# The query tile that two attention heads share: low parts of the queries in one tile, and a copied tile of high keys

**Profile.** How to read it: one execution, slowest core, us unless ns; L and a number is a source line. 1 busy time by engine, 2 the same in 40 slices (tenths; PEclk the granted TensorE clock), 3 DMA queues, 4 the chain that set the end, 5 groups by cost and what they waited for, 6 DMA issues and landing times.

```text
span 1232.0 us, 20089 instructions
## 1 busy us (share of the span) xinstructions
PE 1222.2 (99%) x7649; PEld 1127.6 (92%) x7649; DVE 810.5 (66%) x1722; ACT 589.2 (48%) x1228; POOL 663.3 (54%) x547
## 2 busy tenths in 40 slices
PE   8999999999999999999999999999999999999999
PEld 7999999999999899999989989999998998998998
DVE  7999999986877236776476375375375376476444
ACT  7999999844444244444353243243243243243221
POOL 6688888728976485554254254264264254254220
DMA  6777777401111421222221221221221221222112
GB/s 169 114 122 120 128 121 121 96 18 35 53 52 52 137 87 35 85 69 68 57 83 52 68 86 52 69 86 52 69 86 52 69 79 59 69 69 69 52 35 94
DMA packets 98832, 95.26 MB, mean 77 GB/s; under 512 B 14512, under 2 KB 73200, under 8 KB 98736
## 3 DMA queue, kind: packets, MB, share of 16 engines
q1 hardware_dynamic: 98416, 93.63, 30.8%
q10 hardware_dynamic: 320, 0.34, 0.1%
HBM read 88.47 MB, written 2.40 MB: 74 GB/s over the span
## 4 chain that ended last, share of the span: by engine, by line
PE 93%; ACT 5%; issue 1%; DVE 0%; DMA 0%; ACTq 0%
PE bank L1330 15%; PE bank L1332 14%; PE bank L1331 14%; PE bank L1572 11%; PE bank L1573 11%; PE bank L1574 11%; PE bank L1210 5%; PE bank L1183 4%; PE bank L1223 3%; PE bank L1224 3%; ACT probs L1686 2%; ACT pT_hi L1600 2%; PE bank L1296 1%; PE bank L1298 1%; PE bank L1297 1%; ACT k_st L1625 1%
## 5 line engine op out<-in xcount | busy, mean ns | idle before, releaser
L2275 DVE TENSOR_TENSOR c<-bank,c 128x256 f32<-128x256 f32 (+1 forms) x448 | 197.3, 456 | 281.8 <-PE bank L1332 275.3
L1114 POOL TENSOR_TENSOR w_lo<-w_raw,w_hi 128x512 fp32r<-128x512 f32 x128 | 163.7, 1300 | 287.9 <-ACT w_hi L1600 287.9
L1573 PE MATMUL bank<-w_lo,h_hi 128*128 128x512 f32 x578 | 225.2, 390 | 0.0
L1572 PE MATMUL bank<-w_hi,h_hi 128*128 128x512 f32 x578 | 225.1, 390 | 0.0
L1574 PE MATMUL bank<-w_hi,h_lo 128*128 128x512 f32 x578 | 224.4, 388 | 0.0
L1885 ACT ACTIVATE h_hi<-c 128x256 fp32r<-128x256 f32 (+1 forms) x256 | 112.5, 445 | 160.4 <-DVE c L2275 160.1
L1574 PEld LDWEIGHTS bank<-w_hi,h_lo 128*128 128x128 f32 x578 | 108.5, 188 | 22.9
L1600 ACT ACTIVATE c<-bank 128x256 f32<-128x256 f32 (+1 forms) x64 | 26.3, 410 | 214.9 <-PE bank L1332 214.9
L1572 PEld LDWEIGHTS bank<-w_hi,h_hi 128*128 128x128 f32 x578 | 108.6, 188 | 20.8
L1573 PEld LDWEIGHTS bank<-w_lo,h_hi 128*128 128x128 f32 x578 | 108.6, 188 | 20.0
L2038 DVE TENSOR_REDUCE part_min<-bank 128x1 f32<-128x288 f32 (+2 forms) x216 | 108.6, 552 | 21.1 <-PE bank L1224 19.5
(11 more groups left out here) (224 smaller groups left out, 3192.3 us busy)
## 6 DMA issues: line engine op xcount, KB each, us to landing
w_raw<-in_moe_w SPq DMA_DIRECT2D x64, 512.0 KB, 3.6
w_raw<-in_moe_w SPq DMA_DIRECT2D x64, 256.0 KB, 3.1
q_raw<-in_q SPq DMA_DIRECT2D x30, 288.0 KB, 4.8
k_raw<-in_k SPq DMA_DIRECT2D x30, 288.0 KB, 9.1
v_raw<-in_v SPq DMA_DIRECT2D x16, 288.0 KB
wo_raw<-in_moe_w_out SPq DMA_DIRECT2D x12, 384.0 KB, 3.4
gv_raw<-in_moe_w_gate SPq DMA_DIRECT2D x12, 256.0 KB, 3.0
gv_raw<-in_moe_w_val SPq DMA_DIRECT2D x12, 256.0 KB, 3.4
```

The source lines that it names most:

```text
L1114: ins = nc.gpsimd.tensor_tensor(w2_lo[:, u % 2, c], w2_raw[:, c], f32(w2_hi[:, u % 2, c]), ALU.subtract)
L1572: nc.tensor.matmul(dst, hh, wh, start=(first and c == 0), stop=False)
L1573: nc.tensor.matmul(dst, hh, wl, start=False, stop=False)
L2275: nc.vector.tensor_tensor(dst[:, 0:w], bank[:, (u + b) % 3, 0:w], other[:, 0:w], ALU.add).then_inc(done, 1)
```

**Timings so far.**

| what | value |
|---|---|
| median of 3 runs | 1233.84 us |
| profiled execution, its span | 1233.8 us, 1232.0 us |
| busy share of the span: PE, DVE, ACT, POOL | 99%, 66%, 48%, 54% |
| 128.00 to 162.00 us: PE, DVE, ACT, POOL busy of 34.00 | 33.56, 31.24, 31.18, 28.39 us |
| DMA share and rate, 124.34 to 154.68 us (30.34 us, one pair) | 0.73, 123 GB/s |
| DMA, 126 to 139.7 us | 2.20 MB, mean 160 GB/s |

**Task.**

```python
q_pool = q.reshape(B, H, S // factor, factor, D).mean(axis=3)
scores = scale * np.matmul(q_pool, k.transpose(0, 1, 3, 2))
scores = scores - np.max(scores, axis=-1, keepdims=True)
attn = np.exp(scores)
attn = attn / (np.sum(attn, axis=-1, keepdims=True) + 1e-09)
return np.matmul(attn, v).astype(np.float32)
# then x = (sigmoid(x @ w_gate) * (x @ w_val)) @ w_out
# and out = sum over e of P[:, e] * (relu(x @ w1[e]) @ w2[e])
```

**Modification.** The second head of a pair now has its halves swapped (high keys below, low keys above), so that the low queries of both heads fit in one tile `q_lo` without overlap. For pairs 1 to 7 a tile `k_both` gets the high keys of both heads by two copies within SBUF, and the common tile runs two passes with `q_hi` and one with `q_lo` on `k_both`. The first pair keeps four passes, with low queries of the common tile padded with zeros in `k_both`, which VectorE and GpSimd write. The copies are issued at the end of the pair before. `rows_of(a)` is 64 partitions from `64*a`.

```diff
-            q_lo = pair("q_lo", [PARTS, QT * PARTS], F32R)
+            q_lo, = allocate(s, [("q_lo", [PARTS, 2 * QLEN], F32R)])
...
+                ("split_scale", [PARTS, 4], F32),
+                ("k_both", [PARTS, SEQ], F32R)])
...
         def q_there(h):
-            return q_lo_done[h > 0], h if h else len(FIRST_QPIECES)
+            return q_lo_done[h > 0], h if h else len(FIRST_QPIECES) + 1
...
+            def load_both(p):
+                h = 2 * p
+                sp.wait_ge(k_hi_done, 2 * (h + 1))
+                sp.wait_ge(s_ready, 3 * (PAIR * (p - 1) + COMMON + 1))
+                for a in range(2):
+                    rows = rows_of(1 - a)
+                    sp.dma_start(f32(k_both[rows]), f32(k_st[(h + a) % KRING][rows])).then_inc(both_loaded, 16)
...
                 if h < LAST:
+                    load_both(p + 1)
                     sp.wait_ge(v_split, h + 2)
                     load_v(h + 2)
...
             def k_lo_part(h, piece):
                 st, raw = k_of(h, piece)
-                nc.gpsimd.tensor_tensor(st[rows_of(0)], raw[rows_of(0)], f32(st[rows_of(0)]),
-                                        ALU.subtract).then_inc(k_lo_done[1], 1)
+                rows = rows_of(h % 2)
+                nc.gpsimd.tensor_tensor(st[rows], raw[rows], f32(st[rows]), ALU.subtract).then_inc(k_lo_done[1], 1)
...
                 if p >= 1:
+                    pool.wait_ge(*((v_split, h) if p == 1 else (x_done, p - 1)))
                     split_k(h + 1)
...
             def score(pair, i, j):
-                heads = (0, 1) if i == COMMON else (int(i > COMMON),)
-                for a in heads:
+                keys = slice(SCORE_KEYS[j], SCORE_KEYS[j + 1])
+                low = slice(i * PARTS, (i + 1) * PARTS)
+
+                def high(a, start):
                     t = i - COMMON * a
-                    qs = slice(t * PARTS, (t + 1) * PARTS)
-                    ks = k_st[(2 * pair + a) % KRING][:, SCORE_KEYS[j]:SCORE_KEYS[j + 1]]
-                    nc.tensor.matmul(scores(j), q_hi[a][:, qs], ks, start=(a == heads[0]), stop=False)
-                    mm = nc.tensor.matmul(scores(j), q_lo[a][:, qs], ks, start=False, stop=(a == heads[-1]))
+                    ks = k_st[(2 * pair + a) % KRING][:, keys]
+                    nc.tensor.matmul(scores(j), q_hi[a][:, t * PARTS:(t + 1) * PARTS], ks, start=start, stop=False)
+                    return ks
+
+                if i != COMMON:
+                    ks = high(int(i > COMMON), True)
+                    mm = nc.tensor.matmul(scores(j), q_lo[:, low], ks, start=False, stop=True)
+                elif pair == 0:
+                    ks = high(0, True)
+                    nc.tensor.matmul(scores(j), k_both[:, 0:PARTS], ks, start=False, stop=False)
+                    ks = high(1, False)
+                    mm = nc.tensor.matmul(scores(j), k_both[:, PARTS:2 * PARTS], ks, start=False, stop=True)
+                else:
+                    for a in range(2):
+                        high(a, a == 0)
+                    mm = nc.tensor.matmul(scores(j), q_lo[:, low], k_both[:, keys], start=False, stop=True)
                 mm.then_inc(s_ready, 1)
...
+                if i == COMMON and pair >= 1:
+                    pe.wait_ge(both_loaded, 32 * pair)
...
+            def first_common_lo():
+                dve.wait_ge(const_done, 7)
+                dve.wait_ge(q_hi_done, 1)
+                at = (rows_of(1), slice(COMMON * PARTS, QLEN))
+                lo_part(k_both[rows_of(1), 0:DIM], q_sum[0][at], q_hi[0][at], q_lo_done[0])
```

More of the change, by code:

```diff
@@ L180, in build @@
             o_all = allocate(s, [(f"o_all{n}", [PARTS, QLEN], F32) for n in range(ORING)])
-            o_other, r_rows, part_min, nmax, den, rcol, split_scale = allocate(s, [
+            o_other, r_rows, part_min, nmax, den, rcol, split_scale, k_both = allocate(s, [
                 ("o_other", [PARTS, QLEN], F32),
@@ L187, in build @@
                 ("rcol", [PARTS, 2, QT], F32),
-                ("split_scale", [PARTS, 2], F32)])
+                ("split_scale", [PARTS, 4], F32),
+                ("k_both", [PARTS, SEQ], F32R)])
         with ExitStack() as s:
@@ L305, in build @@
         const_done = sem("const_done")
-        eps_set = sem("eps_set")
+        both_loaded = sem("both_loaded")
         scale_set = sem("scale_set")
@@ L499, in k_of, with k_scale, q_scale, q_lo_of @@
             return k_st[h % KRING][:, k0:k1], k_raw[h % 2][:, k0:k1]
+        def k_scale(h):
+            return split_scale[:, 2 * (h % 2):2 * (h % 2) + 1]
+        def q_scale(h):
+            return split_scale[:, 2 * (h % 2) + 1:2 * (h % 2) + 2]
+        def q_lo_of(a, rows):
+            return q_lo[rows_of(rows), a * QLEN:(a + 1) * QLEN]
         def q_cols(a):
@@ L876, in _ @@
             for a, pad in enumerate((slice(QLEN, QT * PARTS), slice(0, DIM))):
-                nc.gpsimd.memset(f32(q_lo[a][:]), 0.0).then_inc(const_done, 1)
+                nc.gpsimd.memset(f32(q_lo[:, a * QLEN:(a + 1) * QLEN]), 0.0).then_inc(const_done, 1)
                 nc.gpsimd.memset(f32(q_hi[a][:, pad]), 0.0).then_inc(const_done, 1)
-            pool.wait_ge(const_done, 6)
+            nc.gpsimd.memset(f32(k_both[:, 0:2 * PARTS]), 0.0).then_inc(const_done, 1)
+            pool.wait_ge(const_done, 7)
             def sum_q(h):
@@ L890, in q_lo_part @@
                 a = h % 2
-                at = (rows_of(1), q_cols(a))
+                rows = 1 - a
                 pool.wait_ge(*((q_hi_done, h + 1) if h < 2 else (q_hi_late_done, h - 1)))
-                nc.gpsimd.tensor_tensor(q_lo[a][at], q_sum[a][rows_of(1)], f32(q_hi[a][at]),
+                if h == 1:
+                    at = (rows_of(rows), slice(0, DIM))
+                    nc.gpsimd.tensor_tensor(k_both[rows_of(rows), PARTS + DIM:2 * PARTS], q_sum[a][at],
+                                            f32(q_hi[a][rows_of(rows), DIM:2 * DIM]), ALU.subtract)
+                nc.gpsimd.tensor_tensor(q_lo_of(a, rows), q_sum[a][rows_of(rows)], f32(q_hi[a][rows_of(rows), q_cols(a)]),
                                         ALU.subtract).then_inc(q_lo_done[1], 1)
@@ L903, in q_hi_late @@
                 nc.gpsimd.tensor_tensor(q_hi[a][:, q_cols(a)], q_sum[a][:],
-                                        split_scale[:, 1:2].to_broadcast([PARTS, QLEN]),
+                                        q_scale(h).to_broadcast([PARTS, QLEN]),
                                         ALU.mult).then_inc(q_hi_late_done, 1)
@@ L921, in split_second_k @@
                     pool.wait_ge(k_loaded[1], k_loads(1))
-                    pool.wait_ge(scale_set, 4)
-                    nc.gpsimd.tensor_tensor(st, raw, split_scale[:, 0:1].to_broadcast([PARTS, st.shape[1]]),
+                    pool.wait_ge(scale_set, 5)
+                    nc.gpsimd.tensor_tensor(st, raw, k_scale(1).to_broadcast([PARTS, st.shape[1]]),
                                             ALU.mult).then_inc(k_second_hi_done, 1)
@@ L994, in pair_of_heads @@
                     split_second_k(1)
+                    pool.wait_ge(*k_there(1, 2))
                 split_v(h, 0)
@@ L1612, in q_scaled @@
                 return nc.scalar.activation(q_hi[h % 2][:, at], q_sum[h % 2][:, cols], ACT.Copy,
-                                            scale=split_scale[:, 1:2])
+                                            scale=q_scale(h))
             def k_hi_part(h, piece):
@@ L1625, in k_hi_part @@
                     nc.scalar.activation(st, raw, ACT.Copy,
-                                         scale=split_scale[:, 0:1]).then_inc(k_hi_done if h else k_first_hi_done, 1)
+                                         scale=k_scale(h)).then_inc(k_hi_done if h else k_first_hi_done, 1)
             def p_hi(g, j):
@@ L1985, in first_q_lo @@
                     dve.wait_ge(q_hi_done, 1)
-                lo_part(q_lo[0][at], q_sum[0][at], q_hi[0][at], q_lo_done[0])
+                lo_part(q_lo[at], q_sum[0][at], q_hi[0][at], q_lo_done[0])
+            def first_common_lo():
[3 more added lines that the diff above has]
+                lo_part(k_both[rows_of(1), 0:DIM], q_sum[0][at], q_hi[0][at], q_lo_done[0])
             def split_first_k(piece):
@@ L2046, in tile @@
                     p_lo(g - 2, 2)
+                if g == 1:
+                    first_common_lo()
                 if g < 2:
@@ L2063, in _ @@
                 for n, scale in enumerate(scales):
[L2064 to L2067, removed]
+                    at = slice(0, 4, 3) if n == 0 else slice(1, 3)
+                    nc.vector.memset(split_scale[rows_of(a), at], scale).then_inc(scale_set, 1)
+            nc.vector.memset(sums[:, :, 2], EPS).then_inc(scale_set, 1)
+            dve.wait_ge(scale_set, 5)
             dve.wait_ge(q_begin_loaded[0], 32)
```

**Forecast.** TensorE was taken to set the pace around the common tile. Saving 3.7 us in seven pairs, less perhaps 0.2 us at the start, gave 1230.3 us; 0.7 us given back for key waits made 1231.0 us, range 1229.3 to 1238.0 us.

**Outcome.** New time over old: 1.0079, so slower.

The changed kernel took 1243.62 us (median of 6 runs, 1239.97 to 1245.70) against 1233.78 us for the one before (6 runs, 1233.17 to 1234.36): a ratio of 1.0079, 95% interval 1.0068 to 1.0090. It is slower by 9.8 us, where 1231.0 us and a range up to 1238.0 us had been forecast.

What follows compares the result with a forecast made beforehand.

Steps and rivals of the forecast that it cites:

- The gain: Common tile on TensorE: one pass over 384 and one over 288 keys fewer, 0.53 us a pair, 3.7 us in all.
- the slack of the key load: Load queue: some 2.7 us remain before ScalarE takes the next even head's keys; the later issue nearly uses them up.
- the delay of the issue: Load queue: the next even head's key load is issued about 2.4 us later, behind the two waiting copies.
- the landing: Next even head's key load, before the change: issued at 127.72 us, took up to 8.8 us, there by about 137 us.
- The 0.7 us given back: ScalarE's key loads: a short wait or none in most of six pairs, taking 0.7 us off the gain.
- The strongest way to the other side: Load queue: copies delay keys by their full 3.7 us transfer, costing about 12 us; slower by over 0.2% had chance 0.25.

**Why the prediction was wrong.**

**The gain was read rightly.** The forecast took 0.53 us off the common tile in each of seven pairs, 3.7 us in all, since TensorE set the pace there and ScalarE idled 1.31 us behind it. With the copies taken out and three passes left (the third on other keys, a wrong product at the same cost) the kernel took 1230.22 us, 3.6 us below the 1233.8 us of before and 4.1 us below the kernel before as it ran beside it, and ScalarE's idle time fell to 0.79 us.

**The step that failed is the slack of the key load.** The prediction put it so: "Some 2.7 us of slack remain, and the later issue nearly uses them up", and "I expect a short wait or none in most of the six pairs". It gave back 0.7 us for it; measured, the copies cost 13.4 us (1243.62 against 1230.22 us). Three terms under that step were off.

First, the delay of the issue. It was put at 2.4 us in every pair. Measured against the start of a pair's first `nmax` reduction on VectorE, the even head's key load moved in pairs 2 to 6 (counted from 0) from 3.5 us before it to 0.1 us behind it: 3.5 to 3.6 us later. The wait for the odd head's keys (1.3 us, measured on the kernel before with that wait alone) and the issue of the two copies (1.2 us) are the two parts that the forecast had. The third, 1.1 us, it had put at nothing: the loads behind the copies took longer to issue (in the fourth pair 0.73 us for the values and 1.81 us for two of queries, where 0.35 and 1.11 us were usual). In pair 1 the load moved from 36.41 to 44.02 us with the pair starting at 39.9 us in both, 7.6 us later. In the first pair the odd head's keys are scaled one tile later, and the copies wait for that; the wait alone, without copies, moved the load 4.8 us there. It left 4.1 us from the issue of the second half (44.66 us) to the need (48.71 us), and the load took 6.6 us: a wait of 2.6 us in ScalarE. With the small store moved away a wait of 2.2 us was still there, so the later place alone does this. The row in ScalarE's timeline, and the landing of the load's two halves (min/median/max):

```profile
51.33 0.85 ACT L1667 ACTIVATE k_st<-k_raw,split_scale 128x672 fp32r<-128x672 f32 x1 [2.62 <-DMA k_raw<-in_k]
...
DMA to landing us min/median/max: 6.0/6.3/6.6
```

Second, the landing. The 8.2 to 8.8 us in the forecast's rows were taken for the even head's load, but the row covers four loads, and the trace gives a landing only for the odd head's two, which are issued 7 us later. Where the trace shows the even head's load after the change, it lands in 5.9 to 7.5 us in four of six pairs, so the 0.59 MB of copies in front do not hold it long either; on the kernel before with the queue's wait added and the small store moved, without copies, it landed in 5.3 to 6.3 us. The slack before was thus larger than thought (from the second half's issue at 128.4 us to the need at 139.70 us are 11.3 us, against a landing of some 6 us), and after the change 7.7 to 7.9 us were left from issue to need in pairs 2 to 6: enough for 7.5 us.

Third, and not in the forecast at all, the landing is not one number. In pairs 3 and 6 the second half took 9.5 and 12.9 us, and ScalarE waited 1.6 and 5.0 us. What lengthens it is the store of the reciprocals, 640 elements of 4 bytes, issued right behind the keys: with this store moved and the copies left where they are, the kernel took 1232.75 us, 10.9 us less, and the key loads landed in 5.7 to 7.7 us. The same shows without any copies: the kernel before with only the queue's wait added took 1235.53 us with one landing of 12.7 us, and 1233.64 us once the store was moved. Over all profiles, 7 of 24 loads with the store right behind them took 9.3 to 12.9 us, and none of 24 with it moved took over 7.7 us. The kernel before had 11.3 us of slack, which covers three of those seven. Four are longer, so the store probably cost it something now and then too: 33 of 60 executions took over 1234.0 us, against none of 20 with the store moved and no copies. But its one trace shows no such wait, and the medians (1233.55 against 1234.46 us) can't be told apart.

**The main cause** is therefore that the copies, placed ahead of the loads and waiting for late keys, issue the next even head's key load 3.5 us later, 7.6 us in the first pair that has one; this takes away the slack that had hidden two things, the plain landing in pair 1 and the landing stretched by the small store in others. Of the 13.4 us that the copies cost, 2.5 us remain when the store is moved away; the other 10.9 us need both, the late issue and the store right behind it. Loading the keys ahead of the copies, with the copies, the wait and the store as in the change, took 1229.96 us.

**The waits were dearer than their length.** The 0.7 us given back stood for short waits, and nothing in the sum for what follows a wait. ScalarE waited 2.6, 1.6 and 5.0 us on keys, 9.2 us in these three pairs. Summed over the common tiles, the tile behind that of pairs 1 and 6, and against 3.82 us (3.26 us) for an undisturbed one, the loss in pairs 1, 3 and 6 is 3.2 + 0.8 + 1.7 + 6.5 + 0.5 = 12.7 us. About 3.5 us of these are not waits. Pair 3, whose wait was 1.6 us, lost 1.7 us, and its granted clock stayed at 1.00. Pairs 1 and 6 lost 4.0 and 7.0 us for waits of 2.6 and 5.0 us, and in both the granted clock fell to 0.50 behind the wait: a pass over 480 keys took 0.40 us where 0.22 is usual, and the transposes slowed as well. The last pair lost 1.0 us more, which no run here explains.

**The strongest way to the other side** that the forecast named was that the keys wait for the copies' full transfer, with waits of 2 us in six pairs and an end near 1242 us. It had the right place, but not the mechanism: the landing did not grow by the 3.7 us of that transfer (5.9 to 7.5 us in four pairs), and three of the six pairs had no wait at all. That its time came near the measured 1243.62 us is luck. Halving the copies left 1236.74 us, in few and uneven waits, but that also shortened the delay of the issue, to 2.7 us. The chance of 0.25 for all that is slower was small for a load whose slack came from one pair and one landing.

**What to carry to other kernels.**

Before anything is put ahead of loads in an issue queue, list for each load behind it the time from its issue to its need, in every pair or stage and above all the first, and hold against it the longest landing seen, not a median; check that the landing row belongs to that load. Issue what has the least slack first: the same copies cost 13.4 us ahead of the keys, and behind them the kernel took 1229.96 to 1231.35 us, against 1230.22 us without them. A small scattered store right behind a critical load can stretch its landing, and here it could stand behind the next, less urgent load without a measurable cost. Of the versions run here, the keys ahead of the copies with the small store moved is the fastest by its median, 1229.85 us, and beats the kernel before by 0.4%; the three with 1229.85, 1229.96 and 1230.07 us can't be told apart.

**What the runs showed of the hardware.**

Two halves of one load, issued 0.6 us apart to the same buffer's two halves of partitions, landed after 6.0 and 12.9 us in the changed kernel, and after 5.9 and 12.7 us in the kernel before with one more wait. Bandwidth does not hold the late half. Up to 202.7 us the DMA engines are busy and move 132 to 370 GB/s; from there to 207 us they are in most slices busy to a tenth or less and move 0 to 105 GB/s, while the half issued at 195.49 us is still out, until 208.39 us (DMA busy in tenths and GB/s in 40 slices from 201 to 208 us, and the packets):

```profile
DMA  9998999799900660090000999111111103029134
GB/s 266 344 370 211 263 211 237 184 263 132 53 0 0 53 53 26 26 79 26 26 26 26 105 53 93 53 53 53 53 53 40 53 26 53 14 53 158 53 132 205
DMA packets 579, 0.73 MB, mean 104 GB/s; under 512 B 414, under 2 KB 414, under 8 KB 578
```

414 of 579 packets there are under 512 bytes; the other head's store of reciprocals, issued at 200.32 us, falls into the same stretch, so they need not all be the even head's. The Trainium skill says in "DMA: Bandwidth & Descriptors", section "Queues, rings and completion order", that the completion of transfers is not first in, first out per issuing engine. No run here shows two transfers that complete out of order. What the runs show is that a store issued behind a load can lengthen the load's landing; which part of the store holds it, its packets or their order with the completion of the load, was not tried, and why only some pairs are hit is open too.

TensorE's clock does not follow the length of a wait alone. The granted clock fell to 0.50 behind idle times of 2.60 and 4.94 us (the changed kernel) and 2.53 us (the kernel before with the wait alone), and stayed at 1.00 behind 1.58 us (the changed kernel) and behind 3.18 us (the halved copies). Behind the 2.60 us it fell only after about 1 us of passes at full speed:

```profile
53.75 0.50 PE L1250 MATMUL bank<-k_st,q_hi 128*128 128x288 f32 x2 [2.60 <-ACT probs L1728]
...
55.38 0.60 PE L1264 MATMUL bank<-k_both,q_lo 128*128 128x480 f32 x1
```
